# Attention and two gated networks in one kernel: attention's steps placed one by one, pairs of heads, and no fillers between units

### Which function is being tuned?

```python
# q, k, v: (2, 8, 768, 64); n_sink = 4, window = 128
scores = q @ k.T / 8                      # kept where key < n_sink or 0 <= query - key < window
a = softmax(scores)                       # + 1e-9 in the divisor
x = a @ v                                 # heads side by side: 1536 tokens x 512
h = x @ w_in                              # 512 x 2048
g = where(h >= 1, h, where(h <= -1, 0, (h + 1)**2 / 4))
x = g @ w_out                             # 2048 x 512
out = (sigmoid(x @ w_gate) * (x @ w_val)) @ w_out2      # 512 x 1536, 1536 x 512
```

### What was edited?

The steps of attention get places of their own: the minimum, the exponential, the turn, the copy, the weighing, the sinks, the norm, and the turn and cut of x each have a lag behind their unit's scores, one table for tile 0 (ALONE) and one for the interleaved tiles (BESIDE). Heads are worked in pairs: sinks are gathered, turned and weighed once for a pair, one normalization serves a pair's four blocks, and x is turned and cut per pair straight from PSUM, so that cut_x and its buffer go. The fillers between units go; eight stand at the start and three behind. All copies of turned probabilities are ScalarE's; low parts of queries go to GpSimd from the third head on; the weight casts made in tile 0 are five and VectorE's. Queries are loaded once, not twice, the first head's load is split in two, values are loaded per pair in a ring of three, and the first two products of the first network are opened over three of their four parts before the last part of x is there. The way taken for unusual limits is rebuilt too; it does not run with these inputs.

```diff
-EARLY, LATE, STAGES, GDEPTH, PTN, OUTS = 13, 19, 3, 3, 3, 4
-FILLERS, FILL_BANK = 16, 5
+EARLY, LATE, STAGES, GDEPTH, PTN, OUTS, VALUES = 13, 18, 3, 3, 3, 4, 3
+EARLY_QUERIES = 2
+FILLERS, LATER_FILLERS, FILL_BANK = 8, 3, 5
 LAG = 2
+ALONE = dict(scores=0, neg=.5, exp=1, high_q=.1, high_k=.1, low_q=.6, low_k=.6, load=1, gather=1.9, turn_sinks=3.2, copy_sinks=3.5, weigh_sinks=4.3, turn=2.1, copy=2.5,
+             weigh=4, norm=4.6, turn_x=6.3, high_x=6.6, low_x=7.1, values=4.1, sinks=1.5)
+BESIDE = dict(scores=0, neg=.3, exp=2.8, high_q=.5, high_k=-.9, low_q=1.15, low_k=1.75, load=2, gather=3, turn_sinks=6, copy_sinks=6.1, weigh_sinks=8, turn=5.25,
+              copy=5.9, weigh=8.5, norm=8.9, turn_x=10.5, high_x=10.8, low_x=10.7, values=10.6, sinks=10.1)
+FIRST_STAGES, FIRST_CUTS = (8, 10, 12), (17, 21, 25, 29, 33)
...
+        self.per = P // hd
+        self.jobs = [(s, kc * self.per + n) for t in range(self.nt) for kc in range(self.kc)
+                     for s in range(len(self.segments)) if self.segments[s][0] == t for n in range(self.per)]
...
+    def cuts_of(self, j):
+        nq, nk = self.keys_of(j)
+        if j > 0:
+            return [(0, nq, 0, nk)]
+        return [(0, 2 * P, 0, 2 * KB), (2 * P, nq, 2 * KB, nk)]
...
     def turn_prob(self, u):
-        j, n = self.geo.units[u]
         b = self.take_bank("T", ("turn", u))
-        who = "vector" if self.geo.job(j)[2] == 0 and n % 2 == 0 else "scalar"
-        self.copier[u] = (who, self.count(f"s_probT_{who}"))
         self.add("turn", u)
-        self.emptied[b] = (f"s_probT_{who}", self.copier[u][1])
+        self.emptied[b] = ("s_probT", u + 1)
     def weigh(self, u):
         j, n = self.geo.units[u]
-        if n == 0:
-            self.take_bank("O", ("weigh", j))
+        pair = self.geo.pair_of(j)
+        if ("weigh", pair) not in self.bank:
+            self.emptied[self.take_bank("O", ("weigh", pair))] = ("s_norm", pair + 1)
         self.add("weigh", u)
-        if u == self.geo.last_unit(j):
-            self.emptied[self.bank[("weigh", j)]] = ("s_norm", j + 1)
+    def turn_sinks(self, pair):
+        b = self.take_bank("T", ("turn_sinks", pair))
+        self.add("turn_sinks", pair)
+        self.emptied[b] = ("s_sinksT", pair + 1)
     def turn_x(self, t, kc):
-        b = self.take_bank("T" if kc % 2 == 0 else "O", ("turn_x", t, kc))
-        who = "scalar" if kc % 2 == 0 else "vector"
+        b = self.take_bank("X", ("turn_x", t, kc))
         self.add("turn_x", t, kc)
-        self.emptied[b] = (f"s_xT_{who}", self.count(f"s_xT_{who}"))
-    def attention(self, t, pace, high_lag, cut_lag, gather_lag, turn_lag, weigh_lag, x_lag):
+        self.emptied[b] = ("s_x_low0", t * self.geo.kc + kc + 1)
...
+            at, kc, b = m * pace, geo.jobs[j][1] // geo.per, geo.job(j)[3]
+            pair = t * geo.kc + kc
+            outside, last = geo.outside(geo.job(j)[4]), u == geo.last_unit(j)
+            place(at, "scores", action=lambda u=u: self.scores(u))
+            place(at, "neg", u)
+            place(at, "exp", u)
             if n == 0 and j + 1 < len(geo.jobs):
-                due.append((at + high_lag, 1, lambda j=j: self.add("high", j + 1)))
-                due.append((at + cut_lag, 1, lambda j=j: later(j)))
-                s, hb = geo.jobs[j]
-                if hb == 1 and s + 1 < len(geo.segments):
-                    due.append((at, 2, lambda s=s: self.add("values", s + 1)))
-            if u == geo.last_unit(j) and geo.outside(geo.job(j)[4]):
-                due.append((at + gather_lag, 3, lambda j=j: self.add("gather", j)))
-            due.append((at + turn_lag, 3, lambda u=u: self.turn_prob(u)))
-            due.append((at + weigh_lag, 4, lambda u=u: self.weigh(u)))
-        end = (len(units) - 1) * pace + weigh_lag
-        for kc in range(geo.kc):
-            due.append((end + x_lag * (kc + 1), 5, lambda kc=kc: self.turn_x(t, kc)))
+                begin = at + (2 * pace if j == 0 else 0)
+                for stage in ("high_q", "high_k", "low_q", "low_k"):
+                    place(begin, stage, j + 1)
+                if j + 3 < len(geo.jobs):
+                    place(begin, "load", j + 3)
+            if n == 0 and j == geo.jobs_of(t, kc)[0] and pair <= geo.nt * geo.kc - VALUES:
+                place(at, "values", pair + VALUES - 1)
+            if outside and b not in self.sinks_seen:
+                self.sinks_seen.add(b)
+                place(at, "sinks", b)
+            if last and outside:
+                place(at, "gather", j)
+            place(at, "turn", action=lambda u=u: self.turn_prob(u))
+            place(at, "copy", u)
+            place(at, "weigh", action=lambda u=u: self.weigh(u))
+            if last and j == geo.sinks_of(pair)[0][-1]:
+                place(at, "turn_sinks", action=lambda pair=pair: self.turn_sinks(pair))
+                place(at, "copy_sinks", pair)
+                place(at, "weigh_sinks", pair)
+            if last and j == geo.jobs_of(t, kc)[-1]:
+                place(at, "norm", pair)
+                place(at, "turn_x", action=lambda kc=kc: self.turn_x(t, kc))
+                place(at, "high_x", t, kc)
+                place(at, "low_x", t, kc)
...
-    def up(self, net, t, f, kind):
-        self.take_bank("up", ("up", net, t, f, kind))
+    def up(self, net, t, f, kind, first=0, end=None):
+        end = self.geo.kc if end is None else end
+        if first == 0:
+            ring = self.layout["up"]
+            reader = self.reader.get(ring[(self.turn.get("up", -1) + 1) % len(ring)])
+            if reader:
+                self.have(*reader)
+            self.take_bank("up", ("up", net, t, f, kind))
         cut = self.cut_of(net, t, f, kind)
-        self.steps_up += 1
-        self.up_no[(net, t, f, kind)] = self.steps_up
-        for kc in range(self.geo.kc):
+        for kc in range(first, end):
             self.add("up", net, t, f, kind, kc, cut)
             self.tick()
-        self.last_of_slot[self.slot_of[(net, t, f, kind)]] = ("s_up", self.steps_up)
+        if end == self.geo.kc:
+            self.steps_up += 1
+            self.up_no[(net, t, f, kind)] = self.steps_up
+            self.last_of_slot[self.slot_of[(net, t, f, kind)]] = ("s_up", self.steps_up)
...
-        self.layout = {"S": [0, 4], "T": [2, 6], "O": [3, 7]}
+        self.layout = {"S": [0, 4, 1], "T": [2, 6], "O": [3, 7], "X": [5]}
         self.down_banks = [4, 5, 6, 7]
-        self.attended = False
+        self.attended, self.cutter = False, "vector"
         self.place, self.begun, self.beside, self.due, self.placed = 0, 0, [], [], set()
-        early = self.attention(0, pace=1, high_lag=0, cut_lag=1, gather_lag=1.9, turn_lag=2.1, weigh_lag=4, x_lag=1)
-        for m, (_, what, action) in enumerate(early):
+        early = self.attention(0, pace=1, **ALONE)
+        early.append((.5, 1, lambda: self.add("later_masks")))
+        for n, at in enumerate(FIRST_STAGES):
+            early.append((at, 6, lambda n=n: self.add("stage", n)))
+        for at in FIRST_CUTS:
+            early.append((at, 6, self.cut_weights))
+        for _, _, action in sorted(early, key=lambda a: a[0:2]):
             action()
-            if m == 0:
-                self.add("later_masks")
-            if what == 4:
-                self.add("fill")
-            if m >= 20 and m % 8 == 5 and self.can_cut():
-                self.cut_weights()
-        for _ in range(3):
-            if self.can_cut():
-                self.cut_weights()
-        self.cut_x(0, 0)
+        self.cutter = "scalar"
         waiting = []
         steps = [(net, t, f) for net in range(2) for t in range(geo.nt) for f in range(geo.chunks[net])]
         for net, t, f in steps:
             if net == 0 and f == 0:
                 if t + 1 < geo.nt:
-                    self.layout = {"S": [2], "T": [2], "O": [3], "up": [0, 1]}
-                    self.beside = self.attention(t + 1, pace=3.5, high_lag=0.5, cut_lag=1.75, gather_lag=3,
-                                                 turn_lag=5.25, weigh_lag=8.5, x_lag=1.5)
+                    self.layout = {"S": [2], "T": [2], "O": [3], "X": [3], "up": [0, 1]}
+                    self.beside = self.attention(t + 1, pace=3.5, **BESIDE)
                     self.begun = self.place
                 else:
                     self.layout = {"up": [0, 1, 2, 3]}
                     self.attended = True
-            for kind in geo.kinds[net][:-1]:
-                self.up(net, t, f, kind)
-            self.queued.add(("up", net, t, f))
...
+            if (net, t) == (0, 0) and f < 2:
+                if f == 0:
+                    self.up(net, t, 0, "in", 0, geo.kc - 1)
+                    self.up(net, t, 1, "in", 0, geo.kc - 1)
+                self.up(net, t, f, "in", geo.kc - 1)
+            else:
+                for kind in geo.kinds[net][:-1]:
+                    self.up(net, t, f, kind)
             final = f == geo.chunks[net] - 1
             if final:
```

(168 more changed lines are left out.)

507 lines of the change are left out of this document (243 added, 264 removed).

### Where does the old version spend its time?

How to read it: one execution, slowest core, us unless ns; L and a number is a source line. 1 busy time by engine, 2 the same in 40 slices (tenths; PEclk the granted TensorE clock), 3 DMA queues, 4 the chain that set the end, 5 groups by cost and what they waited for, 6 DMA issues and landing times.

```text
span 712.6 us, 9127 instructions
## 1 busy us (share of the span) xinstructions
PE 690.7 (97%) x3330; PEld 560.2 (79%) x3336; DVE 326.1 (46%) x672; ACT 299.2 (42%) x679; POOL 232.0 (33%) x179
## 2 busy tenths in 40 slices
PE   7898999999899999999999999999999999999998
PEld 4676887888778877888887878888888888888886
DVE  7795766676665566446554732111221122211121
ACT  3685555655554555446455551112421122411122
POOL 4473124554521354327488660002400010400011
PEclk7999999999999999999999999999999999999999
DMA  8653223535231231214355341000220001400001
GB/s 219 190 147 102 70 66 91 174 111 161 75 98 50 78 108 46 74 45 132 90 163 161 106 144 32 1 0 30 79 99 1 0 16 30 148 16 0 1 16 59
DMA packets 63132, 57.52 MB, mean 81 GB/s; under 512 B 4688, under 2 KB 47696, under 8 KB 63088
## 3 DMA queue, kind: packets, MB, share of 16 engines
q1 hardware_dynamic: 62928, 56.68, 27.2%
q10 hardware_dynamic: 160, 0.26, 0.1%
HBM read 53.77 MB, written 3.15 MB: 80 GB/s over the span
## 4 chain that ended last, share of the span: by engine, by line
PE 81%; DVE 8%; ACT 3%; DMA 3%; POOL 2%; issue 2%; DVEq 0%; ACTq 0%; POOLq 0%
PE bank L474 23%; PE bank L476 22%; PE bank L475 22%; PE bank L536 4%; PE bank L514 2%; PE bank L499 2%; POOL weight_low_early L885 2%; PE bank L541 1%; DVE half_activated L723 1%; PE bank L500 1%; DMA weight_stage<-in_w_val 1%; DVE q_cut L620 1%; DVE x_low L715 1%; ACT weight_high_early L810 1%; DMA weight_stage<-in_w_in 1%
## 5 line engine op out<-in xcount | busy, mean ns | idle before, releaser
L885 POOL TENSOR_TENSOR weight_low_early<-weight_stage,weight_high_early 128x512 fp32r<-128x512 f32 x119 | 161.9, 1365 | 389.5 <-ACT weight_high_early L810 389.0
L730 DVE TENSOR_TENSOR g_full<-bank,half_activated 128x512 f32<-128x512 f32 x84 | 58.0, 691 | 189.1 <-PE bank L476 161.8
L474 PE MATMUL bank<-x_high,weight_high_early 128*128 128x512 f32 x312 | 127.1, 408 | 2.9 <-issue 2.4
L476 PE MATMUL bank<-x_high,weight_low_early 128*128 128x512 f32 x312 | 122.6, 393 | 0.0
L475 PE MATMUL bank<-x_low,weight_high_early 128*128 128x512 f32 x312 | 122.5, 393 | 0.0
L845 ACT CAST g_high<-g_full 128x512 fp32r<-128x512 f32 x84 | 51.9, 618 | 111.1 <-DVE g_full L730 110.6
L735 DVE TENSOR_TENSOR g_low<-g_full,g_high 128x512 fp32r<-128x512 f32 x84 | 72.3, 860 | 48.7 <-ACT g_high L845 47.9
L810 ACT CAST weight_high_early<-weight_stage 128x512 fp32r<-128x512 f32 x119 | 72.4, 615 | 35.1 <-PE bank L476 10.9
L779 ACT ACTIVATE prob<-neg_scores,neg_max 128x260 f32<-128x260 f32 (+1 forms) x96 | 47.4, 493 | 80.9 <-DVE neg_max L661 80.4
L474 PE MATMUL bank<-g_high,weight_high_early 128*128 128x512 f32 x192 | 79.6, 415 | 0.0
L476 PE MATMUL bank<-g_high,weight_low_early 128*128 128x512 f32 x192 | 75.3, 392 | 0.0
(11 more groups left out here) (92 smaller groups left out, 1062.6 us busy)
## 6 DMA issues: line engine op xcount, KB each, us to landing
weight_stage<-in_w_mid SPq DMA_DIRECT2D x42, 256.0 KB, 2.7
weight_stage<-in_w_in SPq DMA_DIRECT2D x40, 256.0 KB, 2.7
weight_stage<-in_w_out SPq DMA_DIRECT2D x20, 256.0 KB, 2.6
weight_stage<-in_w_gate SPq DMA_DIRECT2D x18, 256.0 KB, 2.8
weight_stage<-in_w_val SPq DMA_DIRECT2D x18, 256.0 KB, 2.9
q_raw<-in_qT SPq DMA_DIRECT2D x30, 128.0 KB, 3.0
out<-out_stage SPq DMA_DIRECT2D x12, 256.0 KB, 2.1
k_raw<-in_kT SPq DMA_DIRECT2D x16, 165.0 KB, 3.0
```

Of the source, the lines that this page charges most:

```text
L474: ten.matmul(dst, lhs[0], rhs[0], start=first, stop=False)
L476: return ten.matmul(dst, lhs[1], rhs[0], start=False, stop=last)
L730: vec.tensor_tensor(gfull[:, i, :], bk[:, :], half[:, i, :], ALU.max if net == 0 else ALU.mult).then_inc(sem["s_full"], 1)
L885: gps.tensor_tensor(slot_low[slot], wstage[:, n % STAGES, :], slot_high[slot].bitcast(F32), ALU.subtract).then_inc(sem["s_weight_low"], 1)
```

### What were the times without the change?

| | before |
|---|---|
| median of 3 runs | 713.95 us |
| the profiled execution: time / span | 715.2 / 712.6 us |
| busy: PE / DVE / ACT / POOL | 690.7 / 326.1 / 299.2 / 232.0 us |
| TensorE at half clock | 12 to 20 us |
| share of the ending chain: PE / DVE / ACT / DMA / POOL | 81 / 8 / 3 / 3 / 2 % |

### What did the forecast say?

The prediction took VectorE to bound tile 0's attention, with ScalarE the limit afterwards. Gains of 8, 1.5, 3 and 2 us, less 1, sum to near 13.5 us, giving 700.5 us, range 692 to 710 us.

### What happened to the run time?

New time over old: 0.9825, so faster.

The kernel takes 702.2 us (median of 4 runs, 699.53 to 702.71) against 713.64 us before (4 runs): a ratio of 0.9825, with a 95% interval of 0.9808 to 0.9842. The forecast was 700.5 us. The profiled execution's span is 700.9 us against 712.6 us.

A forecast was written before the change was run, and what follows sets the result against it.

The forecast's parts named there:

- VectorE is the fullest engine, and its relief turns 50 us into 42.: Tile 0's attention, 12 to 62 us: taking copies, low query parts and normalizations off VectorE wins 8 us.
- the sum: Tile 0's attention: VectorE's 48 of 50 us become near 39; all gains over the kernel come near 13.5 us.
- ScalarE become the limit: Tile 0's attention: ScalarE stays near 40 us busy and becomes the limit once VectorE is relieved.
- The fillers go, so TensorE needn't slow it.: Tile 0's attention: fillers, 10.4 us busy, are dropped, so TensorE need not slow ScalarE.
- The slower outcome that the prediction named, a clock that stays halved: Without fillers the clock stays at 0.50; tile 0's attention takes some 65 us, kernel about 724 us; chance of slower 0.07.
- ScalarE loses casts of 7.9 us and gains as much.: Tile 0's attention: ScalarE loses 7.9 us of weight casts, gains copies and high parts of x, stays near 40 us.
- The start wins 1.5 us, the tile's end 3 us.: Splitting the first head's load may win 1.5 us; turning x by pairs with products placed ahead should win 3 us.
- Later 2 us are won and 1 given back.: After tile 0: fewer sink turns and no x casts win 2 us; missing weight casts and GpSimd queries may return 1.

The follow-up runs named there:

- all three undoings without fillers: Kernel after with one part put back each: VectorE's former work, 707.26 us; thirteen weight casts by ScalarE, 715.9 us; old placing with two score banks, 711.47 us.

### Why was the prediction right in size and wrong in its reason?

**The measured outcome and its main cause.** The kernel went from 713.64 to 702.2 us, 1.75% faster; 700.5 us was forecast. The time is won at the beginning, in the attention of the first 512 tokens, which runs alone ahead of the networks. The last of its 32 exponentials started at 55.0 us before and at 45.0 us after, 1.9 us of that from an earlier start and 8.0 us from the attention itself; this exponential is the mark below. The main cause is that TensorE, at a full clock, is hardly ever left waiting there and carries no fillers. From the ninth exponential to the last, TensorE was idle for 4.4 of 32.6 us before and for 1.0 of 26.3 us after. The two lines, before and then after, give the stretch, its length, the busy time of PE, PEld, DVE, ACT and POOL (with the number of instructions), TensorE's clock, the DMA's share and GB/s:

```profile
22.37:54.96 32.59, 28.17 (x205) 23.27 (x207) 29.06 (x92) 25.03 (x80) 21.51 (x17) 1.00 0.53 152
18.77:45.04 26.27, 25.24 (x190) 22.14 (x190) 19.44 (x72) 22.61 (x82) 19.81 (x16) 0.98 0.55 158
```

Of the 6.3 us between them 3.4 us are this waiting, and the fillers account for about 3.0: that much they cost in this stretch when put back into the changed kernel. The other 1.7 of the 8.0 us lie ahead of the ninth exponential, where the clock was at half speed from 10 us (not 12, as the table of the time before has it) to 20 us before, and from 13 to 19.5 us after; no run tried that part by itself.

Two parts of the change keep the waiting away, and the new arrangement needs both. With the fillers and VectorE's old work put back, the clock was full throughout, TensorE was idle for 0.5 us from 20 us to the mark, and the stretch took 29.3 us. With thirteen weight casts by ScalarE besides, where five by VectorE stood, it took 36.8 us (TensorE idle for 6.7 us); with the old places of the steps and two score banks instead of three it took 35.8 us (idle for 5.1 us). The kernel went from 705.69 to 710.14 and 712.57 us.

**"VectorE is the fullest engine, and its relief turns 50 us into 42."** The 8 us are right, the reason is not, so that the size came out is luck. The copies and low query parts put back on VectorE, with fillers, left the stretch from the ninth exponential to the last at 29.3 us, as with fillers alone, and the kernel at 705.69 against 704.53 us: with the steps at their new places that work cost nothing. Whether it costs something at the old places was not tried. VectorE was the fullest only in the 8 us that the sum took as the rate of all 50 (7.63 us busy from 44 us on); from 20 us to the mark it was busy for 30.84 of 35.0 us, and TensorE for 30.58. Part of the 7.63 us was time in which it was held up. There a step of 4 elements a row, which took 0.16 us at its shortest, took 1.24 us and ended when GpSimd's subtraction did (50.68 and 50.66 us):

```profile
49.35 1.31 POOL L873 TENSOR_TENSOR k_low<-k_raw,k_high 128x528 fp32r<-128x528 f32 x1
...
49.44 1.24 DVE L694 TENSOR_SCALAR row_inverse<-row_sum 128x4 f32<-128x4 f32 x1
```

Without fillers the same work moved the mark to 54.8 us, since the clock was halved from 41 to 54 us. So what moving it bought was a clock that needs no fillers. Nor did ScalarE become the limit, as the sum had it: from 20 us to the mark it was busy for 22.02 of 25.0 us after, TensorE for 23.97, and fillers on TensorE alone cost time.

**"The fillers go, so TensorE needn't slow it."** Half right. Fillers put into the changed kernel cost 3.3 us at the mark and brought the kernel to 704.53 us. But leaving them out of the kernel before made it slower, by 0.38 to 1.01%: the clock was halved from about 28 to past 52 us, and the mark went from 55.0 to 60.7 us. The slower outcome that the prediction named, a clock that stays halved, is real. In the changed kernel the clock was back up before 20 us and did not fall again before the mark, with one TensorE wait of 0.5 us from 20 us on. With the steps' places put back alone it fell at 36.6 us; from 28 to 36 us TensorE had been idle for 1.24 us, in waits of at most 0.46 us. With VectorE's work back alone it fell at 40.6 us, shortly after waits of 1.00 and 0.31 us. The kernel before, with fillers, was idle for 1.56 us from 28 to 36 us and kept its full clock. So the runs without fillers had been idle before the clock fell, but idle time alone does not tell when it falls.

**"ScalarE loses casts of 7.9 us and gains as much."** This is the term that was mis-sized. The sum counted busy time alone, and so took ScalarE's work as a draw. With the clock held by fillers, and VectorE's old work back, casts put back cost 7.5 us from the ninth exponential on. Up to 3.0 us of that belong to how they were put back: ScalarE waited that long, in order, for a weight that was still on its way, and in the kernel before, with its casts at other places, it waited for none. The places of the steps were given no price at all; undone together with the third score bank, they cost 6.4 us there.

**"The start wins 1.5 us, the tile's end 3 us."** They won 1.9 and about 4, which makes good some of what the later part fell short by. The first product of the networks came at 49.2 instead of 64.2 us, which is 5 us more than the attention had won. A part went back at once: both banks for products were taken by the two opened ahead, and the third waited 2.9 us for the first block of g. From 56 to 60 us TensorE was busy for 1.12 us, and the clock was 0.57 from 60 to 64 us. TensorE's longest waits in the whole kernel after (total, times, longest):

```profile
PE bank L575 <- DVE g_full L805: 2.9, 1, 2.9
PE bank L655 <- DVE x_tokens L778: 2.5, 3, 1.0
PE bank L609 <- DVE neg_max L751: 2.1, 6, 0.9
```

**"Later 2 us are won and 1 given back."** Instead this pair of executions lost about 2 us: it was 13.9 us ahead at the second block of g and 11.7 at the last. Executions of one kernel lie 2.0 to 3.2 us apart, so that the 2 us are won is not borne out, and that some are lost is not clear of this spread. Three stages between the same marks (the second, 17th and 33rd block of g, and the end), before and then after, with the columns given above:

```profile
76.70:196.00 119.30, 116.90 (x623) 95.47 (x623) 79.26 (x199) 66.68 (x175) 49.56 (x39) 1.00 0.37 107
196.00:325.10 129.10, 126.42 (x670) 102.18 (x670) 72.65 (x160) 68.73 (x169) 43.49 (x31) 1.00 0.24 71
325.10:712.00 386.90, 383.36 (x1670) 313.06 (x1668) 114.30 (x141) 119.30 (x203) 104.64 (x78) 1.00 0.20 60
```

```profile
62.80:182.90 120.10, 116.81 (x617) 93.76 (x617) 64.15 (x145) 65.99 (x172) 64.78 (x57) 1.00 0.36 104
182.90:312.70 129.80, 126.67 (x663) 100.21 (x662) 63.99 (x143) 67.40 (x169) 51.06 (x38) 1.00 0.27 77
312.70:700.90 388.20, 383.45 (x1671) 313.12 (x1669) 105.07 (x132) 115.84 (x196) 106.25 (x80) 1.00 0.20 61
```

The first number after the stretch is its length: 0.8, 0.7 and 1.3 us more. In the first two, thirteen recorded matmuls fewer (617 and 663 against 623 and 670) left TensorE's busy time as it was, and its idle time grew about as much as the stages (2.4, 2.7 and 3.5 us to 3.3, 3.1 and 4.7). TensorE had been busy for 98 to 99% of these stages already, so there was little to win.

**What stays open.** What casts and places were each worth in the kernel before: put back one by one, each made the stretch longer than it had been there (36.8 and 35.8 against 32.6 us), and both together cost 12.0 us, less than their sum of 13.9, with the clock at 0.57 from 44 to 52 us. The casts stood at evenly spread places and not at those of the kernel before. Working heads in pairs was not tried by itself, nor was what changed the clock's fall before 20 us, nor the third score bank without the places.

### What carries over to other kernels?

Where several in-order queues feed each other, busy shares don't tell which engine to relieve: look at which wait ends last, and at what stands in its queue ahead of the step that is waited for. When undoing one part of a change also brings TensorE's clock down, as all three undoings without fillers did here, the run measures that part and the clock together; repeat it with fillers that hold the clock, and compare from a point where the clock is up in both, before giving the part a price. Filler matmuls may be left out only where a run without them keeps its clock: leaving them out was part of the gain in the changed kernel and a loss in the one before.

### What did the runs show of the hardware that was not expected?

A tiny copy on VectorE can take almost seven times as long when GpSimd is at work. Before, 8 elements a row, with GpSimd's subtraction of the same moment:

```profile
29.85 1.30 POOL L873 TENSOR_TENSOR k_low<-k_raw,k_high 128x528 fp32r<-128x528 f32 x1 [0.37 <-DVE k_high L615]
30.03 1.15 DVE L672 COPY prob_sink<-prob 128x8 f32<-128x8 f32 x1
...
31.32 0.41 PE L514 MATMUL bank<-identity,prob 128*128 128x128 f32 x2 [0.95 <-DVE prob_sink L672]
```

The same copy in the kernel after, with GpSimd idle:

```profile
45.67 0.17 DVE L762 COPY prob_sink<-prob 128x8 f32<-128x8 f32 x1 [1.08 <-ACT prob L869]
...
46.25 1.27 POOL L988 TENSOR_TENSOR weight_low_early<-weight_stage,weight_high_early 128x512 fp32r<-128x512 f32 x1 [1.60 <-DVE weight_high_early L790]
```

The first ends at 31.18 us, when the subtraction does (31.15), and TensorE had waited 0.95 us for it; the second took 0.17 us. All 17 such copies up to 62 us, 8 before and 9 after, go the same way: three before and four after were caught by a subtraction of GpSimd and ended within 0.04 us of it, after 0.54 to 1.15 us, and the other ten took 0.15 to 0.17 us. So some of VectorE's busy time is time held up, and work given to GpSimd can cost VectorE too. The change did not end this; but from 20 us to the mark TensorE waited 2.5 us behind this copy before, and not at all after. The Trainium skill, "SBUF — State Buffer", section "Who interferes with whom", says that VectorE's copies in a two-port mode and GpSimd share a pair of ports, which the first to start holds for its whole instruction; the trace agrees, with 1.15 against 0.17 us.

The clock stayed at half speed, 1.2 GHz, from 36 to 52 us in the kernel before without the fillers between units, though matmuls were recorded busy for 15.9 of those 16 us. With 32 fillers among them, as in the kernel before, it was at full speed in that stretch. A high busy share on the page does not show that the clock is up; the clock has a row of its own.
